# One stage of a two-layer feed-forward kernel: where the b accumulator's halves are added, the order of three VectorE steps, and the pace of the weight pieces

## The edit

In layer 1 the two halves of `acc_b` are no longer added by VectorE when a tile is taken out. ScalarE copies `acc_a` first and then all 128 partitions of `acc_b`, both go to `mid` (256 rows in place of 192), and layer 2 loads the halves a second time, swapped (into `x_swap`, which lies over `x_t`), and adds them on VectorE. The mixes per step for k = 3 to 8 become 3 3 2 2 3 1 in place of 3 3 2 2 2 2. At k = 2 VectorE makes xb's remainder between `g` and `g_hi`. The weight pieces of layer 2 come one to a tile in the last two iterations, which are now both unrolled: ScalarE rounds a piece at the end of step 7, GpSimd takes its remainder at step 2 of the next tile; before, GpSimd did both, up to three pieces to a tile.

```diff
+    LOOPED = ITERS - 2
-    mid = nc.dram_tensor("mid", (TILES, D, TOK), F32, kind="Internal").ap()
+    mid = nc.dram_tensor("mid", (TILES, 2 * P, TOK), F32, kind="Internal").ap()
...
-        def take_output(act, s, i, t):
...
-            act.activation(y_b_lo[:], acc_b[DB:P, :], ACT.Copy).then_inc(s.y_b_lo_ready, 1)
-            act.activation(y_a[:], acc_a[:], ACT.Copy).then_inc(s.y_a_ready, 1)
+            act.activation(y_a[:], acc_a[:], ACT.Copy).then_inc(s1.y_a_ready, 1)
+            act.activation(y_b[:], acc_b[:], ACT.Copy).then_inc(s1.y_b_ready, 1)
...
-            dve.wait_ge(s.y_b_lo_ready, tiles(i, t + 1))
-            dve.tensor_tensor(y_b[:], acc_b[0:DB, :], y_b_lo[:], ALU.add).then_inc(s.y_b_ready, 1)
...
-        mix_steps = {3: 3, 4: 3, 5: 2, 6: 2, 7: 2, 8: 2}
+        mix_steps = {3: 3, 4: 3, 5: 2, 6: 2, 7: 3, 8: 1}
...
+        def sum_mid(dve, i, t):
+            b = t % 2
+            dve.wait_ge(s2.x_loaded[b], i * (BATCH // 2 * LOADS2) + LOADS2 * (t // 2 + 1))
+            dve.tensor_tensor(x_raw[:, b, TOK:2 * TOK], x_raw[:, b, TOK:2 * TOK], x_swap[:, b, :],
+                              ALU.add).then_inc(x_summed, 1)
...
+                if c >= 1 and k == PAIRS - 1 and piece_at(i, t, 0) is not None:
+                    hi_of_weights(piece_at(i, t, 0))
...
-                if c >= 1 and k == PAIRS - 1:
-                    take_output_b(dve, s1, i, t)
                 activation(i, c + 2)
+                if c >= 1 and k == 2 and tile_exists(i, t + 1):
+                    lo_part_b(dve, s1, mixed[:, 1, :], i, t + 1)
                 for m in mixes:
                     mix(dve, i, t + 2, m)
                 if pair_exists(i, c + 2):
                     g_hi_on_dve(dve, s1, i, c + 2)
                 if is_late(c):
                     reduce_turns(i, c + LEAD)
-                if c >= 1 and k == 2 and tile_exists(i, t + 1):
-                    lo_part_b(dve, s1, mixed[:, 1, :], i, t + 1)
...
-                if isinstance(i, int) and k in (3, 5, 8) and state["piece"] < PIECES:
...
-                    pool.tensor_scalar(hi, stage_view(m), 1.0, 0.0, ALU.mult, ALU.add).then_inc(w_hi, 1)
+                m = piece_at(i, t, 1)
+                if k == 2 and m is not None:
...
-            for o in (0, DB):
-                sp.dma_start(x_raw[o:o + DB, b, TOK:2 * TOK], src[P:D]).then_inc(s2.x_loaded[b], 16)
+            sp.dma_start(x_raw[:, b, TOK:2 * TOK], src[P:2 * P]).then_inc(s2.x_loaded[b], 16)
+            sp.dma_start(x_swap[0:DB, b, :], src[D:2 * P]).then_inc(s2.x_loaded[b], 16)
+            sp.dma_start(x_swap[DB:P, b, :], src[P:D]).then_inc(s2.x_loaded[b], 16)
...
+                if c >= 1 and k == PAIRS - 1 and tile_exists(i, t + 2):
+                    sum_mid(dve, i, t + 2)
```

More of the change, by code:

```diff
@@ L115, in mixed_ffn_kernel @@
         x_t = sb("x_t", [P, 2, HALO + TOK])
+        x_swap = x_t[:].rearrange("p a n -> p (a n)")[:, 0:2 * TOK].rearrange("p (a n) -> p a n", a=2)
         past = sb("past", [P, BATCH, 2, HALO])
@@ L125, in mixed_ffn_kernel @@
         y_a = sb("y_a", [P, TOK])
-        y_b = sb("y_b", [DB, TOK])
-        y_b_lo = sb("y_b_lo", [DB, TOK])
+        y_b = sb("y_b", [P, TOK])
         y_b2 = sb("y_b2", [P, TOK // 2])
@@ L146, in mixed_ffn_kernel @@
         x_taken = sem("x_taken")
+        x_summed = sem("x_summed")
         mix_step = sem("mix_step")
@@ L311, in lo_part_b, with take_output @@
                               ALU.subtract).then_inc(s.xb_lo, 1)
-        def take_output(act, s, i, t):
-            act.wait_ge(s.g_free, pairs(i, G_BUFS + PAIRS * (t + 1)))
-            act.wait_ge(s.y_free, tiles(i, t + 1))
-            act.activation(y_b_lo[:], acc_b[DB:P, :], ACT.Copy).then_inc(s.y_b_lo_ready, 1)
-            act.activation(y_a[:], acc_a[:], ACT.Copy).then_inc(s.y_a_ready, 1)
+        def take_output(act, i, t):
+            act.wait_ge(s1.g_free, pairs(i, G_BUFS + PAIRS * (t + 1)))
+            act.wait_ge(s1.y_free, tiles(i, t + 1))
+            act.activation(y_a[:], acc_a[:], ACT.Copy).then_inc(s1.y_a_ready, 1)
+            act.activation(y_b[:], acc_b[:], ACT.Copy).then_inc(s1.y_b_ready, 1)
         HALF = TOK // 2
@@ L333, in take_last_output_b @@
                               ALU.add).then_inc(s2.y_b_ready, 1)
-        def take_output_b(dve, s, i, t):
-            dve.wait_ge(s.y_b_lo_ready, tiles(i, t + 1))
-            dve.tensor_tensor(y_b[:], acc_b[0:DB, :], y_b_lo[:], ALU.add).then_inc(s.y_b_ready, 1)
         def hi_count(s, i, c):
@@ L381, in run_steps @@
                 step1(0, c)
-            with eng.Fori(0, ITERS - 1) as i:
+            with eng.Fori(0, LOOPED) as i:
+                for c in range(1, IT_PAIRS + 1):
+                    step1(i, c)
+            for i in range(LOOPED, ITERS - 1):
                 for c in range(1, IT_PAIRS + 1):
@@ L397, in run_steps, with last, piece_at @@
                 step2(ITERS - 1, c)
+        def last(i):
+            return isinstance(i, int) and i == ITERS - 1
+        def piece_at(i, t, after):
+            m = (i - LOOPED) * BATCH + t - after if isinstance(i, int) else -1
+            return PIECES + m if 0 <= m < PIECES else None
         def body(c):
             return (c - 1) // PAIRS, (c - 1) % PAIRS + 1
-        LOADS2 = 3 * 16
+        LOADS2 = 4 * 16
         SPLIT_STEP = IT_PAIRS - PAIRS + 2
@@ L464, in split_mid @@
             act.wait_ge(s2.x_loaded[b], i * (BATCH // 2 * LOADS2) + LOADS2 * (t // 2 + 1))
+            act.wait_ge(x_summed, tiles(i, t + 1))
             hi_parts(act, s2, x_raw[:, b, 0:TOK], x_raw[:, b, TOK:2 * TOK], i, t)
+        def sum_mid(dve, i, t):
[3 more added lines that the diff above has]
+                              ALU.add).then_inc(x_summed, 1)
         def take_input(act, i, t):
@@ L525, in step @@
                 if c >= 1 and k == PAIRS:
-                    take_output(act, s1, i, t)
+                    take_output(act, i, t)
                 if not is_late(c):
@@ L541, in step @@
                     take_input(act, i, t + 2)
-                if isinstance(i, int) and c == SPLIT_STEP:
+                if last(i) and c == SPLIT_STEP:
                     act.wait_ge(s1.h_ready, pairs(i, IT_PAIRS - PAIRS))
@@ L647, in step @@
                         mix(dve, 0, 1, m)
-                if isinstance(i, int) and c == SPLIT_STEP + 1:
+                if last(i) and c == SPLIT_STEP - 1:
+                    sum_mid(dve, 0, 0)
+                if last(i) and c == SPLIT_STEP + 1:
                     lo_part_b(dve, s2, x_raw[:, 0, TOK:2 * TOK], 0, 0)
@@ L658, in pool_layer1 @@
             lo_part_a(pool, s1, mixed[:, 0, :], 0, 0)
-            state = {"piece": 0}
             def step(i, c):
@@ L668, in step @@
                     lo_part_a(pool, s1, mixed[:, 0, :], i, t + 1)
-                if isinstance(i, int) and k in (3, 5, 8) and state["piece"] < PIECES:
-                    m = PIECES + state["piece"]
+                m = piece_at(i, t, 1)
+                if k == 2 and m is not None:
                     _, _, hi, lo, _ = pieces[m]
-                    state["piece"] += 1
-                    wait_stage(pool, m)
-                    pool.tensor_scalar(hi, stage_view(m), 1.0, 0.0, ALU.mult, ALU.add).then_inc(w_hi, 1)
                     pool.wait_ge(w_hi, m + 1)
                     pool.tensor_tensor(lo, stage_view(m), hi.bitcast(F32), ALU.subtract).then_inc(w_lo, 1)
-                if isinstance(i, int) and c == SPLIT_STEP:
+                if last(i) and c == SPLIT_STEP:
                     lo_part_a(pool, s2, x_raw[:, 0, 0:TOK], 0, 0)
@@ L726, in sp_layer1 @@
             sp.sem_inc(s1.y_free, 1)
-            to_load = list(range(PIECES, 2 * PIECES))
             def tile(i, t):
@@ L731, in tile @@
                     load_raw(sp, i, t + 3)
[L732 to L736, removed]
+                if piece_at(i, t, 0) is not None:
+                    load_weights(sp, piece_at(i, t, 0))
+                if last(i) and t == BATCH - 2:
                     load_mid(sp, 0, 0)
@@ L742, in tile @@
                 sp.wait_ge(s1.y_b_ready, tiles(i, t + 1))
-                sp.dma_start(dst[P:D], y_b[:]).then_inc(s1.stored, 16)
+                sp.dma_start(dst[P:2 * P], y_b[:]).then_inc(s1.stored, 16)
                 sp.wait_ge(s1.stored, tiles(i, t + 1, 32))
                 sp.sem_inc(s1.y_free, 1)
-            with sp.Fori(0, ITERS - 1) as i:
+            with sp.Fori(0, LOOPED) as i:
                 for t in range(BATCH):
                     tile(i, t)
-            for t in range(BATCH):
-                tile(ITERS - 1, t)
-            assert not to_load
+            for i in range(LOOPED, ITERS):
+                for t in range(BATCH):
+                    tile(i, t)
         def load_mid(sp, i, t):
@@ L761, in load_mid @@
                 sp.wait_ge(x_turned, TILES)
+                sp.wait_ge(mix_step, TILES * MIX)
             else:
@@ L865, in step @@
                                              ALU.subtract, ALU.max).then_inc(s2.g_ready, 1)
```

(5 more changed lines are left out.)

## What the kernel has to compute

```python
# x (4, 4096, 192); weight (8, 7); w_in (192, 2048), w_out (2048, 192), twice
w = exp(weight - max(weight)); w = w / (sum(w) + 1e-9)      # per head
x = causal 7-tap mix of x along the sequence with w[head]   # 16384 x 192
h = x @ w_in1;  g = h * cos(h);                  x = g @ w_out1
h = x @ w_in2;  g = where(h > 0, h, exp(min(h, 0)) - 1);  return g @ w_out2
```

## Where the time went without the edit

| | us |
|---|---|
| time, median of 3 (lowest to highest) | 2475.25 (2473.04 to 2479.17) |
| time of the profiled execution | 2476.28 |
| its span in the trace | 2474.3 |
| TensorE busy | 2403.8 (97%) |
| VectorE busy | 1688.4 (68%) |
| ScalarE busy | 1595.7 (64%) |
| GpSimd busy | 1372.0 (55%) |

### Profiler output for the unedited kernel

One profiled execution on the slowest core, in us unless ns is written; L12 is line 12 of the kernel. 1 busy time (PEld: TensorE's weight loads), 2 busy tenths in 40 slices (PEclk: granted clock), 3 DMA queues, 4 the chain that ended last, 5 costly groups with the idle time before them and its releaser, 6 DMA issues.

```text
span 2474.3 us, 31367 instructions
## 1 busy us (share of the span) xinstructions
PE 2403.8 (97%) x10688; PEld 1965.0 (79%) x10688; DVE 1688.4 (68%) x1840; ACT 1595.7 (64%) x1803; POOL 1372.0 (55%) x596
## 2 busy tenths in 40 slices
PE   4999999999999999999899999999999999999999
PEld 3878778787787877877688888888888888888887
DVE  7999898998999989999874444444444444444443
ACT  4777777777777777777675555555555555555554
POOL 2555555555555555555766555555555555555554
PEclk9999999999999999999999999999999999999999
DMA  3010010110101101011200000000000000000000
GB/s 94 16 31 23 22 30 15 30 30 15 30 15 30 30 15 30 15 30 47 57 21 26 30 19 26 30 21 23 30 21 23 30 21 23 30 21 23 30 13 13
DMA packets 77430, 66.56 MB, mean 27 GB/s; under 512 B 25169, under 2 KB 62033, under 8 KB 77393
## 3 DMA queue, kind: packets, MB, share of 16 engines
q1 hardware_dynamic: 77393, 66.09, 9.2%
HBM read 40.90 MB, written 25.17 MB: 27 GB/s over the span
## 4 chain that ended last, share of the span: by engine, by line
PE 72%; DVE 12%; issue 8%; ACT 4%; POOL 3%; DVEq 0%; DMA 0%; POOLq 0%; SPq 0%; ACTq 0%
PE acc_a L269 20%; PE acc_b L275 13%; PE slot L250 8%; PE slot L254 8%; PE slot L253 8%; PE slot L251 8%; PE slot L252 8%; DVE mixed L562 4%; DVE g L619 3%; POOL g_lo L372 3%; DVE g_hi L360 2%; DVE phase L608 2%; ACT phase L510 2%; ACT phase L518 1%; PE slot L799 1%
## 5 line engine op out<-in xcount | busy, mean ns | idle before, releaser
L372 POOL TENSOR_TENSOR g_lo<-g,g_hi 128x1024 fp32r<-128x1024 f32 x512 | 1251.4, 2444 | 1072.9 <-DVE g_hi L360 879.6
L864 DVE SCALAR_TENSOR_TENSOR g<-phase,slot 128x1024 f32<-128x1024 f32 x256 | 312.6, 1221 | 629.3 <-ACT phase L835 611.2
L833 ACT ACTIVATE phase<-slot 128x1024 f32<-128x1024 f32 x256 | 263.4, 1029 | 494.0 <-PE slot L254 494.0
L501 ACT ACTIVATE phase<-slot 128x1024 f32<-128x1024 f32 x256 | 263.4, 1029 | 252.4 <-PE slot L254 250.5
L250 PE MATMUL slot<-xa_hi,in_a_hi 128*128 128x512 f32 x1024 | 403.9, 394 | 12.7 <-DVE g L619 6.7
L253 PE MATMUL slot<-xb,in_b_hi 128*128 128x512 f32 x1024 | 400.0, 391 | 0.0
L251 PE MATMUL slot<-xa_lo,in_a_hi 128*128 128x512 f32 x1024 | 400.0, 391 | 0.0
L252 PE MATMUL slot<-xa_hi,in_a_lo 128*128 128x512 f32 x1024 | 399.8, 390 | 0.0
L254 PE MATMUL slot<-xb,in_b_lo 128*128 128x512 f32 x1024 | 399.5, 390 | 0.0
L619 DVE TENSOR_TENSOR g<-phase,slot 128x1024 f32<-128x1024 f32 x256 | 310.8, 1214 | 86.2 <-ACT phase L518 86.0
L360 DVE CAST g_hi<-g 128x1024 fp32r<-128x1024 f32 x448 | 346.2, 773 | 11.2
(11 more groups left out here) (77 smaller groups left out, 2462.5 us busy)
## 6 DMA issues: line engine op xcount, KB each, us to landing
x_raw<-in_x SPq DMA_DIRECT2D x32, 384.0 KB, 3.5
out<-out_t SPq DMA_DIRECT2D x32, 384.0 KB, 2.6
mid<-y_a SPq DMA_DIRECT2D x32, 256.0 KB, 2.0
x_raw<-mid SPq DMA_DIRECT2D x32, 256.0 KB, 2.8
x_raw<-mid SPq DMA_DIRECT2D x64, 128.0 KB, 2.9
x_raw<-in_x SPq DMA_DIRECT2D x32, 128.0 KB, 3.2
mid<-y_b SPq DMA_DIRECT2D x32, 128.0 KB, 2.3
stage<-in_moe_w_out SPq DMA_DIRECT2D x4, 512.0 KB, 4.2
```

Source lines behind the costliest of these rows:

```text
L372: pool.tensor_tensor(g_lo[:, c % G_BUFS, :], g[:, c % 2, :], g_hi[:, c % G_BUFS, :].bitcast(F32), ALU.subtract).then_inc(s.g_lo_ready, 1)
```

## Timing with the edit

Run time went down by 0.89%.

The kernel after takes 2454.85 us (median; 2453.79 to 2455.18) and the kernel before, run beside it, 2476.46 us. The ratio is 0.9911, with a 95% interval of 0.9899 to 0.9923: 21.6 us less. The profiled span went from 2474.3 to 2452.0 us.

What follows compares the result with a forecast made beforehand. The prediction took TensorE to bound both layers. It summed 16 us from removing the acc_b addition and 3 us net from spreading the weight pieces to a 19 us gain: 2456 us, 2445 to 2469 in 8 of 10 cases.

Steps and rivals of the forecast that it cites:

- xb's remainder: Layer 1, put before g_hi of pair 4: 1.85 us that delays that g_lo, which should still have room.
- The weight pieces: Layer 1, 900 to 1200 us: spreading them returns about 6 us of idle time, net gain 3 us after ScalarE's rounding.
- its two parts: The gains summed in the forecast: 16 us from removing the acc_b addition in layer 1, 3 us from spreading weight pieces.
- added sums: Layer 2: sums on VectorE, busy there for 227.57 of 500 us, should cost nothing because TensorE never idles.
- The addition: Layer 1, acc_b halves on VectorE: holds g back 0.60 us; removal gains 0.55 us in some 30 tiles, 16 us.
- the wait of pair 2: Layer 1: TensorE's second product of pair 2 waits 0.76 us for GpSimd's g_lo; forecast to fall to some 0.15 us.
- The rounding on ScalarE: Layer 1, right ahead of the acc_a copy: may cost up to half a microsecond in each of seven tiles.
- The way to the other side: Layer 1: TensorE's wait moves to another pair, 0.5 us longer in 30 tiles, 2490 us; slower by over 0.3%: 0.07.
- the first term: Layer 1: the gain from taking out VectorE's addition of the acc_b halves, 16 us.
- the second: Layer 1, window from 900 to 1200 us: the net gain from spreading the bunched weight pieces, 3 us.

## Afterwards

### Why the time was right and its two parts were not

The main cause has two parts. First, VectorE no longer adds the halves of `acc_b` inside an unbroken run of work that ends in the `g_hi` that GpSimd and TensorE wait for: with that alone the kernel took 2464.04 us, 11.7 less than before, and had the whole steady gain of the full change (2647 matmuls from 300 to 900 us, against 2620). Second, the weight pieces of layer 2 no longer stand in front of a `g_lo` that TensorE needs: two kernels that both have the moved sum and xb's old place, and differ in the pieces and in the order of the mixes, took 2464.04 and 2451.38 us, 12.7 less, and putting the mixes back in the full change moved nothing (2454.04 against 2454.85 us). The new place of xb's remainder costs 3.5 us (2454.85 against 2451.38 us).

- Layer 2, where TensorE never idles, was to take the added sums for nothing. Right: 2246 and 2249 matmuls in the same 500 us.
- The addition was to free 0.55 us in each of some 30 tiles, 16 us. The mechanism was right and the size too large: a steady tile gained 0.39 us, and the sum alone 11.7 us; the wait of pair 2 fell from 0.76 to 0.24 us in the full change and not to 0.15. The step that failed was to take all of the 0.60 us by which the addition held `g`: the two mixes behind it then began before GpSimd had ended its `g_lo`, and took 1.61 us in place of 1.40.
- The weight pieces were put at a net gain of 3 us, from 6 us of extra idle time in the window from 900 to 1200 us. This term was mis-sized by more: on top of the moved sum it measured 12.7 us. The step that failed was to price the bunched stretch by that window, which held four of its seven pieces. Between 1140 and 1320 us, which holds all seven, the full change takes 10 us of idle time away (13.2 to 3.1), and counted in matmuls, with the short gaps and the slower clock, 59 more or 13 us.
- The rounding on ScalarE was to cost up to half a microsecond per piece tile. In the full change, which copies `acc_a` first, a piece tile is 0.37 us longer than a steady one. With the spread pieces alone, in the old order of the copies, it was 1.0 us longer in each of seven tiles, and they returned only 6.3 us. So the pieces and the sum help each other: alone they give 6.3 and 11.7 us, and together, with xb's remainder in its old place, 24.3, which is 6.3 more than 18.0. Two things on record are together of about that size: the new order of the copies, with a copy of 0.59 us no longer ahead of that of `acc_a`, goes with 0.63 us less in each of seven piece tiles, 4.4 us; and with the sum alone the granted clock of TensorE fell to 0.50 for about 10 us where the pieces are bunched, against 3.4 us in the kernel before and none with the pieces spread, which is some 3 us more lost to the clock. Their shares were not measured apart.
- xb's remainder was priced at 1.85 us and was to have room ahead of `g_hi`. It took 0.90 us there; the `g_lo` behind it had room, the reduction after it hadn't and started 0.7 us late.
- The way to the other side, a wait that moves to another pair and grows by 0.5 us in each tile, half came true: a wait came up at pair 6, but of 0.15 us as shown idle, and the period of a tile didn't grow.

The total of 2456 us came within 1.2 us of the measured 2454.85 by luck, because errors cancelled: the first term was 4.3 us too large (16 against 11.7), the second 9.7 too small (3 against 12.7), and the 3.5 us of xb's place were not in the sum.

### What to carry to other kernels

When work is taken out of an engine's unbroken run, the operations behind it move against what the other engines do at that moment; read from the trace which of them now overlap before the whole duration is booked as gain. Price a bunched stage over its whole length and by counted matmuls, and look at the granted clock there. And a wait that disappears is worth only what the period of the loop shrinks by: compare matmuls per stretch, not the wait.

### What the runs showed of the hardware that was not expected

Two VectorE products of 128x512 with a scalar took 0.88 us, and 2.52 us where GpSimd subtracted 128x1024 beside them: 1.64 us more, of the 1.83 us in which both were under way. With a weight piece to a tile and all of its work left on GpSimd the kernel took 2469.55 us, no less than with its rounding on ScalarE (2469.40 us). A wait can also cost more than its length. In the kernel before, TensorE waited 1.85 us for a `g_lo` up to 1188.23. It was busy for 5.73 of the 8 us up to 1188, which hold most of that wait, at a granted clock of 1.00. From 1188.5 to 1191.9 it then had 0.50 (its level of 1.2 GHz), and matmuls started some 0.43 us apart in place of 0.227; in the next window it was at 1.00 again:

```profile
1188.50:1191.90 3.40, 3.40 (x9) 2.61 (x9) 2.57 (x3) 1.02 (x1) 3.40 (x2) 0.50 0.11 19
1192.00:1200.00 8.00, 8.00 (x37) 6.63 (x36) 5.91 (x8) 4.07 (x4) 5.89 (x4) 1.00 0.00 1
```

With the addition moved to layer 2 alone, and the pieces still bunched, the clock fell like this three times between 1149 and 1208 us; with the pieces spread it did not fall between 60 us and the end of layer 1.
